# First expert layer: VectorE takes the next unit's rows before the slot's intermediate chunk

## The edit

In each slot 1 of the first expert layer, VectorE does `keep_x` of the next unit (the copy of the gates and the low half of its rows) ahead of `keep_hidden` of this slot, and no longer behind it. The other slots and the second layer keep their order.

```diff
         keep_x(0)
         for s, (i, g) in enumerate(SLOTS):
+            if g == 1 and i + 1 < UNITS:
+                keep_x(i + 1)
             if i < UNITS:
                 keep_hidden(i, g)
-            if g == 1 and i + 1 < UNITS:
-                keep_x(i + 1)
             if g == 2 and 0 <= i - 2 < UNITS:
                 keep_rows(i - 2)
```

## What the kernel has to compute

```python
logits = x @ w_gate                      # 8 experts
expert_idx = np.argmax(logits, axis=1)
gate_w = probs[np.arange(N), expert_idx]
for e in range(E):
    mask = expert_idx == e
    h = np.maximum(x[mask] @ w1[e], 0.0) # 128 -> 1024
    ye = h @ w2[e]                       # 1024 -> 128
    out[mask] = gate_w[mask, None] * ye  # second layer: also times a sigmoid
```

## Where the time went without the edit

| | |
|---|---|
| time, median of 3 | 2211.37 us (2210.76 to 2214.62) |
| the profiled execution | 2211.84 us, span 2210.0 us |
| busy share of the span | TensorE 93%, VectorE 75%, GpSimd 60%, ScalarE 44% |
| VectorE, intermediate chunk (L1357) | 388 times, mean 689 ns |
| VectorE, low half of the rows (L1351) | 56 times, median 682 ns, from 912.6 us |
| rank matmul (L1252) | 49 times, median 168 ns, 953.7 to 1570.7 us |
| granted TensorE clock, 950 to 1425 us | 1.00 |

### Its profile

How to read it: one execution, slowest core, us unless ns; L and a number is a source line. 1 busy time by engine, 2 the same in 40 slices (tenths; PEclk the granted TensorE clock), 3 DMA queues, 4 the chain that set the end, 5 groups by cost and what they waited for, 6 DMA issues and landing times.

```text
span 2210.0 us, 37642 instructions
## 1 busy us (share of the span) xinstructions
PE 2051.5 (93%) x11012; PEld 1688.2 (76%) x11012; DVE 1646.6 (75%) x3538; ACT 971.2 (44%) x1655; POOL 1318.1 (60%) x1554
## 2 busy tenths in 40 slices
PE   7999999999999894699999999988399999999996
PEld 5888888888888653588888888877378888888896
DVE  3888888888888659677777777766577777777785
ACT  2111111111111060376676667666266566566674
POOL 1999999999999630436666667554313333333342
PEclk8999999999999995699999999999799999999998
DMA  3111111111111144111111111112701111111110
GB/s 105 46 50 50 50 50 50 50 50 51 51 51 51 61 192 135 36 27 42 42 42 42 43 42 41 36 33 29 211 20 43 45 47 44 45 48 42 35 42 18
DMA packets 96260, 120.85 MB, mean 55 GB/s; under 512 B 14942, under 2 KB 83682, under 8 KB 95362
## 3 DMA queue, kind: packets, MB, share of 16 engines
q1 hardware_dynamic: 75330, 81.72, 12.6%
q0 software_dynamic: 18624, 36.51, 6.1%
q10 hardware_dynamic: 2176, 1.07, 0.2%
HBM read 82.42 MB, written 38.71 MB: 55 GB/s over the span
## 4 chain that ended last, share of the span: by engine, by line
PE 50%; DVE 2%; ACT 2%; issue 2%; SPq 1%; DMA 0%; POOL 0%; ACTq 0%; DVEq 0%; POOLq 0%
PE bank L1204 8%; PE bank L1206 8%; PE bank L1205 8%; PE bank L1539 7%; PE bank L1541 7%; PE bank L1540 7%; PE bank L1242 2%; PE bank L1199 1%; SPq L1156 1%; PE bank L1534 1%; PE bank L1576 1%; DVE w2s L1679 1%; ACT ht L1615 1%; ACT w2s L1604 1%; DVE w2s L1363 0%
## 5 line engine op out<-in xcount | busy, mean ns | idle before, releaser
L1522 POOL DMA_INDIRECT out<-orow,xg_b x194 | 194.9, 1005 | 423.5 <-DVE orow L1688 371.9
L1357 DVE SCALAR_TENSOR_TENSOR ht<-bank,ht 128x512 fp32r<-128x512 f32 x388 | 266.9, 689 | 171.5 <-ACT ht L1294 166.1
L1667 DVE SCALAR_TENSOR_TENSOR ht<-bank,ht 128x512 fp32r<-128x512 f32 x388 | 259.1, 685 | 150.1 <-ACT ht L1615 143.9
L1615 ACT ACTIVATE ht<-bank 128x512 fp32r<-128x512 f32 x388 | 229.0, 599 | 216.0 <-PE bank L1541 216.0
L1177 POOL DMA_INDIRECT regions<-srow,place_a x194 | 193.0, 995 | 205.4 <-DVE place_a L1448 160.3
L1294 ACT ACTIVATE ht<-bank 128x512 fp32r<-128x512 f32 x388 | 230.9, 596 | 185.1 <-PE bank L1206 181.7
L1167 POOL DMA_INDIRECT xg_a<-token_rows,pick x194 | 220.6, 1137 | 148.9 <-issue 148.6
L344 ACT ACTIVATE uparts<-us 128x540 fp32r<-128x540 f32 x64 | 41.9, 654 | 589.1 <-PE bank L373 482.5
L436 DVE TENSOR_TENSOR tmp<-bank,consts 90x512 f32<-90x512 f32 (+1 forms) x320 | 197.6, 618 | 50.0 <-POOL yb L520 37.0
L519 POOL TENSOR_TENSOR side<-tmp 90x256 f32<-90x256 f32 (+1 forms) x320 | 212.6, 665 | 17.6 <-DVE tmp L438 13.0
L520 POOL TENSOR_TENSOR side<-tmp 90x256 f32<-90x256 f32 (+1 forms) x320 | 212.5, 664 | 0.0
(11 more groups left out here) (235 smaller groups left out, 5394.8 us busy)
## 6 DMA issues: line engine op xcount, KB each, us to landing
us<-xc SPq DMA_DIRECT2D x64, 180.0 KB, 2.5
vs<-vc SPq DMA_DIRECT2D x64, 180.0 KB, 2.3
xe<-xc SPq DMA_DIRECT2D x64, 180.0 KB, 2.3
xg_b<-regions SPq DMA_DIRECT2D x41, 260.0 KB, 2.8
token_rows<-big SPq DMA_DIRECT2D x3, 2580.0 KB, 8.2
w_parts<-w1a SPq DMA_DIRECT2D x8, 512.0 KB, 6.9
w_whole<-w2a SPq DMA_DIRECT2D x8, 512.0 KB, 7.9
w_next<-w1b SPq DMA_DIRECT2D x8, 512.0 KB, 10.2
```

The costliest lines, as they stand in the source:

```text
L1357: V.scalar_tensor_tensor(ht[:, 1, cols], bank[:, g % 4, :], 0.0, ht[:, 0, cols].bitcast(F32), ALU.max, ALU.subtract).then_inc(hid_lo, 1)
L1615: nc.scalar.activation(ht[:, 0, 512 * g:512 * g + 512], bank[:, g % 4, :], ACT.Relu).then_inc(hid_hi, 1)
L1667: V.scalar_tensor_tensor(ht[:, 1, cols], bank[:, g % 4, :], 0.0, ht[:, 0, cols].bitcast(F32), ALU.max, ALU.subtract).then_inc(hid_lo, 1)
```

## Forecast, written ahead of the run

The prediction took TensorE's order of work to set the time in the first expert layer's four-tile units. Gains of 11.0 us there and 0.5 us in two-tile units gave 2199.9 us, range 2196.5 to 2204.0.

## Timing with the edit

The edit hardly moved the run time (-0.41%).

The changed kernel takes 2203.92 us (median of 6 executions, 2201.71 to 2206.01) against 2211.95 us for the kernel before (6 executions beside it, 2210.76 to 2214.62). The ratio is 0.9959, with a 95% interval of 0.9949 to 0.9969: 6.9 to 11.3 us less, likeliest 8 to 9. The profiled execution took 2205.18 us, span 2203.4 us.

A forecast was written before the change was run, and what follows sets the result against it.

The forecast's parts named there:

- The claim that "issue" idle time was really this wait: Slot 2 of four-tile units: TensorE's rank matmul waits for VectorE's low half of the next rows, costing about 0.30 us.
- The four-tile term: Sets 0 to 37, ranks in four-tile units: the wait goes whole, 38 x 0.29 us = 11.0 us gained.
- The late chunk costs nothing: Chunk 1 of the unit is done 0.75 us later; TensorE needs it only in slot 5, over 2 us later.
- The rival: 56 units: delayed chunk holds up VectorE's row scaling and weight split, 0.2 us each, near 2223 us; slower given 0.02.
- The two-tile term: Two-tile units: an earlier rank mostly waits longer for VectorE's running count; 0 to 2 us gained, likeliest 0.5.

## Looking back

### Why the prediction was right, and where it missed

The measured 2203.92 us lies just inside the range of 2196.5 to 2204.0 us, 4.0 us above the 2199.9 us forecast; faster was forecast with a chance of 0.93. The direction, the place and the mechanism in the four-tile units hold. The sizes were too favourable, one a little, one in sign: 11.5 us were forecast, and the median fell by 8.0 us. That the time still lies inside the range, by 0.1 us, is luck: the executions spread from 2201.71 to 2206.01 us.

**The main cause.** TensorE is full in the four-tile units of the first expert layer. In 37 of them, from the fourth to the last but one, it stood about 0.3 us ahead of the rank matmul, waiting for VectorE to finish the low half of the next unit's rows, which stood behind an intermediate chunk. With the chunk moved behind them, the rank follows the matmul ahead of it after 0.23 us and no longer 0.53 us, and the part of the layer that holds these units (from the turn of unit 4, TensorE's transposition of its rows, to the turn of unit 42) takes 476.01 us where it took 485.99. That this wait is what was paid for is shown without touching VectorE: with VectorE's order of before and the rank matmuls issued one slot later, the kernel took 2203.13 us against 2212.57, and the four-tile part 476.84 us. With the new order in the four-tile units alone it took 2203.15 us, and the four-tile part 476.12 us.

**The claim that "issue" idle time was really this wait**: right. The profile named no releaser, and the prediction read it from two units of the same trace, one where the rows had been ready 0.1 us before the rank and one where they had been ready for 0.75 us. Emptying the wait from either side removed the idle time.

**The four-tile term, 38 x 0.29 = 11.0 us**: right in mechanism, 10% too large. The three traces of the changed kernel give 9.98, 9.96 and 9.97 us. Two things are in the difference. The last of the 38 ranks had no wait to lose. The unit after it has two tiles, its low half takes 0.41 us and not 0.68, and in the kernel before it ended at 1426.60, ahead of the rank:

```profile
1426.84 0.18 PE L1252 MATMUL bank<-upto_a,small 128*128 128x8 bf16 x1
```

This rank came 0.24 us after the matmul ahead of it. The other 37 gave 0.27 us each, not 0.29, from the matmul ahead of the rank to the one behind it: 0.57 us before, 0.30 after, on average.

**The late chunk costs nothing**: right. The rival, 0.2 us lost in each of the 56 units to the delayed chunk, did not come. In a unit of the changed kernel the chunk (L1357) ended at 1166.18, counted from the turn ahead of it 0.5 us later than before and not the 0.75 us forecast, and TensorE first reused its bank in slot 5, at 1169.04. The profile of the changed kernel lists no wait of TensorE between 950 and 1425 us.

**The two-tile term, +0.5 us of gain**: this step failed. It expected that a rank issued earlier would mostly wait longer for VectorE's running count, and a small gain from the rest. The first half held in the main: the rank's holes, 7.2 us, only moved. TensorE is not full there; 1.2 us came back ahead of the turn, where it waits for that count, and 5.4 us ahead of the next unit's layer 1 (holes of 0.75 to 0.92 us, where by the code TensorE waits for ScalarE's copy of the layer's weights), a place that the prediction did not name. The two-tile part, from the turn of unit 42 to the last, took 112.97 us against 112.90: no gain. And in two of the four traces with the new order in these units the granted clock fell to 0.83 in three windows of 10 us, and the part took 116.29 us, 3.39 more, which the prediction had no term for. With the new order in the two-tile units alone the trace showed the same three stretches and the same 3.39 us, and the kernel took 2214.60 us against 2212.57 (ratio 1.0005, 0.9996 to 1.0014).

**Why the clock fell** is argued, not shown. Before, there was for instance a hole of 1.10 us at the rank and one of 1.35 us at the turn, 2.4 us of matmuls between them:

```profile
1459.12 0.17 PE L1252 MATMUL bank<-upto_a,small 128*128 128x8 bf16 x1 [1.10 <-issue]
...
1462.91 0.41 PE L1199 MATMUL bank<-consts,xg_a 128*128 128x128 f32 x2 [1.35 <-DVE run L1433]
```

After, at the same unit, the holes are 0.87 us (at layer 1) and 1.51 us (at the turn), with under 1 us of matmuls between. The holes lie closer, and each of the three slow stretches began within a microsecond of such a pair (0.87 and 1.51, 0.34 and 1.47, 0.75 and 1.47 us; the 0.34 is itself 0.75 where no slow stretch stands ahead of it). Other pairs of 0.75 and 1.48 us in the same trace were followed by none. The Trainium skill, "TensorE: Matmul & The Clock Gate", Part 1, says that the clock gate follows how busy TensorE has been, lists two states, 1.2 and 2.4 GHz, and says that the gate's window runs free, so that the same kernel starts with more or fewer slow matmuls from run to run. The trace agrees on the two states (0.12 and 0.22 us from one 256-column matmul to the next). A free phase would also fit that two executions with the same holes of 0.87 and 1.51 us kept the full clock; no run here shows the phase. No run here moved the holes apart again within the new order, and two of four traces against none of three is few: whether the new order brings the slow stretches at all, and whether the closeness of the holes does it, stays open.

**What was left over.** The marks in the traces give 10.0 us gained, less 0 or 3.4; the timed executions give 8.0 (6.9 to 11.3). Much of the spread between executions arises ahead of the first rank: the turn of unit 4 starts anywhere from 947.66 to 950.52 us in seven traces, 2.9 us apart, and what follows the turn of unit 55 differs by 1.3 us. So the two executions of the changed kernel without the 3.4 us took 2204.00 and 2203.91 us, little less than the 2205.18 us of the one with it; they reached the turn of unit 4 2.0 and 2.3 us later than that one did.

### What to carry to other kernels

Where one engine is full, look for the few points at which its distance from one start to the next is larger than its pace, and ask by the code what each waits for: "issue" beside such a hole may be a semaphore wait that ended about 0.1 us before the start. Such a wait can be emptied from either side, by an earlier producer or by a later consumer; here the part with these places became 10.0 us shorter by the one and 9.2 us by the other, and the consumer's side touched one number. Where an engine is not full, an earlier producer may only move the hole, as here, where 7.2 us of holes moved and nothing was gained: make the change only in the units where the trace shows a gain. Whether holes moved closer together lower TensorE's clock is not shown here; look at the granted clock before and after.

### What the runs showed of the hardware that was not expected

Two holes within 4 us, of 0.34 to 0.87 and of about 1.5 us, were at times followed by 3 to 4 us at 1.2 GHz, although TensorE was never idle longer than 1.51 us there; each such stretch cost 0.9 to 1.4 us (the distances of the turns around it, against those of an execution without). The same program kept the full clock in two other executions. The loss, where it came, was the same to 0.01 us in two different kernels (116.29 us both), and at the same three places.
